# An early Sigmoid on ScalarE, and another order of five loads, in a fused mLSTM, mixer and gated convolution kernel

**Profiler page.** How to read it: one execution, slowest core, us unless ns; L and a number is a source line. 1 busy time by engine, 2 the same in 40 slices (tenths; PEclk the granted TensorE clock), 3 DMA queues, 4 the chain that set the end, 5 groups by cost and what they waited for, 6 DMA issues and landing times.

```text
span 273.2 us, 5354 instructions
## 1 busy us (share of the span) xinstructions
PE 262.7 (96%) x2046; PEld 246.3 (90%) x2046; DVE 162.1 (59%) x380; ACT 115.7 (42%) x223; POOL 92.6 (34%) x104
## 2 busy tenths in 40 slices
PE   8999888999999999989999999999999999999994
PEld 8988676788899999989999998999999999999884
DVE  5679974666855765547964225446742168743583
ACT  3664762657455325464336224322232342232632
POOL 3136898506959411285419100000040000050400
PEclk9999999999999999999999999999999999999999
DMA  7699978866833202200000010000000100000012
GB/s 215 191 289 326 321 251 274 285 176 197 265 131 123 75 2 86 74 0 1 2 0 1 30 45 0 2 0 0 2 0 24 50 0 2 1 0 1 30 45 72
DMA packets 14969, 24.53 MB, mean 90 GB/s; under 512 B 1632, under 2 KB 11072, under 8 KB 14944
## 3 DMA queue, kind: packets, MB, share of 16 engines
q1 hardware_dynamic: 10512, 17.49, 20.1%
q10 hardware_dynamic: 4432, 6.70, 7.3%
HBM read 22.18 MB, written 2.02 MB: 89 GB/s over the span
## 4 chain that ended last, share of the span: by engine, by line
PE 83%; DVE 5%; ACT 5%; issue 3%; POOL 3%; ACTq 0%; POOLq 0%; DVEq 0%
PE shared L1211 30%; PE h_ps L1388 23%; PE hv_ps L1230 3%; PE hv_ps L1234 3%; PE shared L1347 3%; PE s_ps L1459 2%; PE h_ps L1320 2%; PE s_ps L1320 2%; PE s_ps L1272 2%; PE h_ps L1453 2%; DVE prob L978 2%; PE shared L1286 1%; PE shared L1332 1%; PE s_ps L1262 1%; PE shared L1351 1%
## 5 line engine op out<-in xcount | busy, mean ns | idle before, releaser
L1143 DVE SCALAR_TENSOR_TENSOR h_lo<-shared,h_hi 128x384 fp32r<-128x384 f32 x48 | 26.7, 557 | 38.8 <-ACT h_hi L868 38.4
L1388 PE MATMUL h_ps<-ch_hi,h_hi 128*128 128x320 f32 x144 | 45.5, 316 | 0.0
L868 ACT ACTIVATE h_hi<-shared 128x384 fp32r<-128x384 f32 x48 | 23.4, 489 | 50.3 <-PE shared L1211 47.4
L1388 PE MATMUL h_ps<-ch_hi,h_lo 128*128 128x320 f32 x144 | 44.5, 309 | 0.0
L1388 PE MATMUL h_ps<-ch_lo,h_hi 128*128 128x320 f32 x144 | 44.3, 308 | 0.0
L1211 PE MATMUL shared<-u_hi,ch_hi 128*128 128x384 f32 x96 | 32.9, 343 | 0.1
L1211 PE MATMUL shared<-u_lo,ch_hi 128*128 128x384 f32 x96 | 32.5, 339 | 0.0
L1211 PE MATMUL shared<-u_hi,ch_lo 128*128 128x384 f32 x96 | 32.5, 338 | 0.0
L1083 DVE SCALAR_TENSOR_TENSOR gate<-x,conv_sb,gate 128x384 f32<-128x384 f32 x44 | 28.4, 655 | 2.3 <-ACT gate L900 1.2
L1388 PEld LDWEIGHTS h_ps<-ch_hi,h_hi 128*128 128x128 f32 x144 | 27.1, 188 | 0.4 <-issue 0.2
L1388 PEld LDWEIGHTS h_ps<-ch_lo,h_hi 128*128 128x128 f32 x144 | 27.1, 188 | 0.0
(11 more groups left out here) (202 smaller groups left out, 577.4 us busy)
## 6 DMA issues: line engine op xcount, KB each, us to landing
G_all<-G_scratch SPq DMA_DIRECT2D x10, 512.0 KB, 4.7
v_in<-vn SPq DMA_DIRECT2D x12, 164.0 KB, 5.3
k_in<-kT SPq DMA_DIRECT2D x24, 80.0 KB
q_in<-qT SPq DMA_DIRECT2D x24, 80.0 KB
stage<-ch ACTq DMA_DIRECT2D x3, 640.0 KB, 5.2
out<-o_sb SPq DMA_DIRECT2D x12, 160.0 KB, 1.8
kn_in<-kn SPq DMA_DIRECT2D x10, 160.0 KB, 5.2
stage<-ch ACTq DMA_DIRECT2D x2, 768.0 KB, 5.3
```

Source lines behind the costliest of these rows:

```text
L868: act.activation(h_hi[i % 3][:], ps_of(key)[:, 0:T], ACT.Relu).then_inc(hi_ready, 1)
L1143: took(dve.scalar_tensor_tensor(out=h_lo[i % 3][:], in0=ps_of(key)[:, 0:T], scalar=0.0, in1=h_hi[i % 3][:].bitcast(F32), op0=ALU.max, op1= ...
L1388: last = pe.matmul(h2_ps[t][:, 0:DM], a[:, tile_cols(t)], w[:, f, :], start=(f == 0 and n == 0), stop=(f == FT - 1 and n == 2))
```

**Old kernel.**

| what | value |
|---|---|
| time, median of 3 | 274.98 us (274.62 to 275.45) |
| the profiled execution's own time | 275.0 us |
| its span in the profile | 273.2 us |
| TensorE matmul busy | 262.7 us, 96% of the span |
| VectorE, ScalarE, GpSimd busy | 162.1, 115.7, 92.6 us |
| granted TensorE clock, mean | 0.999 of full |
| chain of waits that ended last | TensorE 83%, VectorE 5%, ScalarE 5% |
| load of G for one unit, issue to landing | 512 KB, median 4.7 us |
| load of tok1, issue to landing | 768 KB, 7.4 us |

**Task.**

```python
# 1 attention (mLSTM), per token t
m_new = np.maximum(f_gate[:, :, t] + m, i_gate[:, :, t])
C = f_stab[..., None, None] * C + i_stab[..., None, None] * einsum('bhd,bhe->bhde', vt, kt)
n = f_stab[..., None] * n + i_stab[..., None] * kt
y[:, :, t] = sigmoid(o_gate[:, :, t]) * einsum('bhde,bhe->bhd', C, qt) / maximum(abs(n.q), 1.0)
# 2 token and channel mixer
u = x + (np.maximum(xt @ w_tok1, 0.0) @ w_tok2).transpose(0, 2, 1)
x = u + np.maximum(u @ w_ch1, 0.0) @ w_ch2        # 320 x 1536 and 1536 x 320
# 3 gated convolution
gate = sigmoid(causal 5-tap convolution of x per column)
out = (gate * (x @ w_val)) @ w_out
```

**Change tried.** Two things are done.

- ScalarE runs one more Sigmoid, of a 128x1 tile (`spark`), at the end of its attention step of unit 11, where the hi parts of the value weights have just been made. `spark` gets memory of its own for that; nothing reads its result.
- SyncE issues `tok1`, then keys and queries of unit 2, behind the write of G to the scratch and ahead of the wait for that write. G of unit 2 comes after them, then `kn` and `v` of unit 2, as before ahead of unit 3. The order was: write of G, wait, G of unit 2, `tok1`, keys, queries, `kn`, `v`.

```diff
-        spark = early("spark", [P, 1])
...
+        spark = sb("spark", [P, 1])
...
             def chunk(u):
-                if u > 2:
-                    G_chunk(u)
+                G_chunk(u)
                 k_chunk(u)
                 q_chunk(u)
...
             sp.wait_ge(G_rows_ready, 1)
             sp.dma_start(G_dram[:, :], G_rows[:]).then_inc(G_saved, 16)
+            sp.dma_start(tok1_sb[:].rearrange("p (c e) -> p c e", e=E_TOK),
+                         tok1.rearrange("(c p) e -> p c e", p=P)).then_inc(tok1_in, 16)
+            k_chunk(2)
+            q_chunk(2)
             sp.wait_ge(G_saved, 16)
             G_chunk(2)
-            sp.dma_start(tok1_sb[:].rearrange("p (c e) -> p c e", e=E_TOK),
-                         tok1.rearrange("(c p) e -> p c e", p=P)).then_inc(tok1_in, 16)
-            for u in range(2, NU):
+            kn_chunk(2)
+            v_chunk(2)
+            for u in range(3, NU):
                 chunk(u)
...
                 if n + 1 < NC:
                     exps(u + 1)
+                if (b, n) == (1, NC - 1):
+                    act.activation(spark[:], spark[:], ACT.Sigmoid)
                 if (b, n) in LOAD_AT:
                     piece(act, LOAD_AT[b, n])
```

**After the run.** The edit saved 0.54% of the run time.

The changed kernel takes 274.03 us (median of 20 executions, 272.3 to 275.43) against 275.29 us before (20 executions, 274.62 to 276.91). The ratio is 0.9946, 95% interval 0.9927 to 0.9965: 0.54% faster, which is 1.5 us by the ratio and 1.26 us by the two medians. The profiled execution after took 275.36 us (span 273.6) and is thus one of the three longest of its 20. It is read by stretches, not by its total.

A forecast was written before the change was run, and what follows sets the result against it. Around 120 us TensorE was taken to set the pace, nearly full to the end after its one wait. 274.98 us less 0.75 for that wait and 0 for the loads gave 274.2 us, range 273.6 to 275.0.

The forecast's parts named there:

- ScalarE's table load goes into idle time and TensorE's wait disappears: Unit 11's attention end: 1.28 us load and tiny sigmoid fit ScalarE's 2.91 us wait; TensorE's wait until 122.07 goes.
- It is worth 0.75 us: Hidden tile 1, near 122 us: TensorE's whole 0.75 us wait for VectorE's h_lo goes, most of it reaching the end.
- The loads count 0: Reordered loads of tok1 and unit 2: nothing in that stretch waited for keys, queries or tok1, so gain 0.
- G of unit 2 may land late without harm: G of unit 2 issued near 14.6 instead of 12.68, landing near 19.3; VectorE wants it at 21.36.
- The rival that was priced at 275.4 us: G lands at about 22.5, VectorE starts unit 2's exponents 1.1 us late, on the chain; slower overall had chance 0.07.
- within 0.3% of before: Outcome class for the whole kernel's time, chance 0.50, beside faster by over 0.3% at 0.43 and slower at 0.07.

**Why the prediction was right, and which term of it was wrong.**

The main cause of the measured gain is the moved table load: with the small sigmoid alone the kernel took 274.12 us against 275.13, ratio 0.9959 (0.9934 to 0.9985), and the traces of before and after show 1.0 us won between 118 and 128 us and nothing else of that size. All three traces with the small sigmoid gain it there, and none of the others does. The rest comes from the loads, whose new order alone gives 274.48 us, ratio 0.9973 (0.9954 to 0.9992). Both together measured 0.9946, and 0.9944 when measured again on the chip of the two halves.

- **ScalarE's table load goes into idle time and TensorE's wait disappears: right.** The forecast was that the load of Sigmoid's table, moved to the end of unit 11's attention step, fits into a wait of ScalarE of 2.91 us. The load (1.28 us) and the sigmoid of one column (0.20 us, as estimated) stand between the value weights' conversion and a hidden tile that then still waits 1.39 us for VectorE. At the start of stage 1 TensorE's wait for VectorE's h_lo is gone, in the changed kernel and with the sigmoid alone; with the loads alone it is there, 0.7 us. The Trainium skill, page "ScalarE: Activation LUTs", section "What ACT_TABLE_LOAD costs", gives about 1283 ns for the load, which every trace here agrees with; it adds some 1380 ns for draining the engine at each switch, and the trace before shows none: 0.02 us from the end of h_hi to the load, and the gate's Sigmoid 0.02 us after the load, so the measured cost is 1.3 us in all.
- **It is worth 0.75 us: too small, it measured 1.0.** The forecast took over the profile's idle time of TensorE ahead of the transpose. That counts idle time from the end of a matmul as drawn. Matmuls of 384 columns are drawn 0.34 us long but start 0.17 us apart, so the next one would have started 0.17 us before that end. 0.75 + 0.17 is the 0.92 us by which the transpose drew nearer (1.35 us late at the tile before it, 0.43 at the transpose), and another 0.08 us come by 127 us.
- **The loads count 0, because nothing in that stretch waited for them: wrong as a term of the sum, where they measured 0.27%, 0.7 us.** In the one trace of before nothing waited, but the queries of unit 2 landed at 21.27 us for scores that start at 21.78. The prediction looked for waits and not for the margin behind them. In the old order tok1's 768 KB are issued ahead of keys and queries on the same queue; tok1 finished at 20.5 us and the queries just behind it. In another trace with the old order (the small sigmoid alone) they landed at 23.28, TensorE waited 1.53 us, and the wait was on the chain. With a second 768 KB load at that place the kernel took 277.97 us in the old order, and 274.69 us in the new one, where the queries still landed 1.6 us ahead of the need, against 275.66 us before on that chip. The wait in the old order's trace was 2.86 us then; the queries landed at 23.28 as in the trace that waited 1.53 us, but the scores were ready for them at 20.46. In the new order the queue works on tok1 from 9.7 us on, while keys and queries wait for the scores of unit 0 anyway. The Trainium skill, page "DMA: Bandwidth & Descriptors", section "Queues, rings and completion order", says that each DMA engine takes the descriptors of a ring in order; the landings here, tok1 first and the last of the queries 0.8 us behind it in the trace before, agree.
- **G of unit 2 may land late without harm: right.** It was issued at 16.96 us instead of 12.68 in the profiled execution, later than the 14.6 of the forecast, since that execution's matmuls and so the scores of unit 0 were late. ScalarE waited 0.55 us for it, then 1.62 us for VectorE; VectorE started on it at 22.73, 1.8 us after it landed at 20.96, and nothing was lost. With the loads alone it was issued at 14.40 and landed at 19.58, near the 14.6 and 19.3 of the forecast. The rival that was priced at 275.4 us, G so late that VectorE waits for it, shows in no trace.
- **The time of 274.2 us (273.6 to 275.0) against 274.03 measured** is near by luck in part. The forecast started from 274.98 us, the median of three executions; the twenty measured beside the changed kernel gave 275.29, and from there the forecast gain of 0.75 us leads to 274.54. The other 0.5 us are the two terms above, 0.25 us of the wait and up to 0.7 us of the loads. The gain of 0.54% is about twice the forecast 0.28%, and the likeliest outcome by the forecast, within 0.3% of before (0.50), did not come.

What stays open: how often and how long the kernel before waits for these queries. Of the three traces in the old order one had no wait, one 1.53 us, and the one with the additional copy 2.86 us, and only single executions were profiled. That the loads alone gain 0.27% would be a wait of 0.7 us on average, an estimate. The gain is there among the fastest executions too: of 12 with the new order alone four took 273.33 to 273.89 us, and the fastest of 25 before took 274.03. TensorE's matmuls double their rate somewhere between 4.6 and 12.9 us, by execution; where they do it early (near 5.6 us in the trace with the second load), the scores want the queries at 20.46, and the earliest landing in the old order was 21.27. So the old order may take back what an early rise gives, but no trace of the kernel before shows such an execution. Moving tok1 alone behind the loads of unit 2 let the queries land at 18.57 us and measured 0.9979 (0.9946 to 1.0011), which doesn't decide whether it gains as much.

**What to carry to other kernels.**

Before a load is called free, look at its margin, from landing to need, and not only at whether the profiled execution waited: a transfer that lands 0.5 us ahead of its reader in one execution is 1.5 us late in another with the same order of loads. Put a large load that is needed late into a stretch in which the queue has nothing to do, ahead of loads that have to wait for a semaphore anyway, and not directly ahead of small urgent ones. Trigger an activation table switch with a one-column operation where ScalarE waits for another engine, behind the last use of the old table; here that was worth 1.0 us of 275.

**What the runs showed of the hardware.**

- The moment at which TensorE's matmuls double their rate at the start moves from execution to execution of the same kernel: near 13 us in one trace after, near 4.6 us in the other, near 10 us before, with the same instructions at the start. 16 matmuls that start at 8.74 us take 3.67 us in one and 2.59 us in the other; the matmuls behind them, from 13 us on in the faster one, start 1.37 us later. The starts are 0.21 us apart before that moment and 0.11 behind it, a factor of two like that between 1.2 and 2.4 GHz, but PEclk printed 1.00 in those first stretches, so the durations have to be read. The Trainium skill, page "TensorE: Matmul & The Clock Gate", section "Part 1: The HAM clock gate", says that this moment isn't tied to the kernel's start and varies between runs, by some 500 ns; that it varies the traces bear out, but by 8 us and not by 0.5.
- Within a wait of 2.86 us of TensorE the granted clock fell to 0.50 (1.2 GHz) at about 22.6 us and stayed there for 6.8 us, in which 16 scores took 3.78 us against 2.05. With the wait of 1.53 us it did not fall: its 16 scores took 2.05 us.
